# Expert tiles that begin with their switch and the rest part's up products, expert 0's rest part without a switch, and an earlier transpose of the last x2

### What does this kernel compute?

```python
def reference(q, k, v, ...):
    attn_out = _attn_ref(q, k, v)                       # 4 x 8 heads x 576 x 64, local and strided masks
    x = attn_out.transpose(0, 2, 1, 3).reshape(2304, 512)
    x = _moe_ref(x, w_in, w_out)                        # h = x @ w_in; g = h * sigmoid(1.702 h); g @ w_out
    return _moe2_ref(x, w_skip, w_gate, w1, w2)

def _moe2_ref(x, w_skip, w_gate, w1, w2):               # w1: 8 x 512 x 1024, w2: 8 x 1024 x 512
    do_compute = x @ w_skip > 0
    out = x.copy()
    xc = x[do_compute]
    logits = xc @ w_gate
    e_idx = np.argmax(logits, axis=1)
    gate_w = softmax(logits)[np.arange(len(xc)), e_idx]
    for e in range(8):
        mask = e_idx == e
        h = np.maximum(xc[mask] @ w1[e], 0.0)
        y[mask] = gate_w[mask, None] * (h @ w2[e])
    out[do_compute] = xc + y
    return out
```

### What does the change do?

In an expert tile the switch comes first instead of after the first half's up products (`e_up(t, p, 0)`), which move into its two branches, behind the rest part's up products. The transpose of the rest rows of tile t + 1 (`next_rest`) moves from the middle of tile t + 1's first up products to the end of tile t. The order in which ScalarE and VectorE split the next weights and serve the current tile changes with it, and for tile 1 the rest rows of tile 0 and 1 are written after two more chunks. Expert 0's rest part is always computed, without a switch and without the clearing of its PSUM banks. At the joint of the two layers the last `x2` is copied ahead of the split of expert 0's inputs, and transposed ahead of its first products.

```diff
@@ ScalarE
             all_tiles(act, tile)
+            copy_x2(NT - 1)
             xe_split_hi(0, 0)
-            copy_x2(NT - 1)
+            act.wait_ge(x2_transposed, NT * 2 * TJ - TJ)
+            nc.scalar.activation(x2T[:, 0, :, :], ph[0][:, :].rearrange("p (k t) -> p k t", t=P), ACT.Copy).then_inc(x2T_copied, TJ)
             act.wait_ge(x2_copied_a, NT)
             act.wait_ge(x2_copied_v, NT)
             for dst in (x2_dram, out):
                 act.dma_start(dst[N - TT:N, :].rearrange("(j p) d -> p j d", p=P), x2[:, :, :]).then_inc(last_x2_stored, 16)
-            act.wait_ge(x2_transposed, NT * 2 * TJ - TJ)
-            nc.scalar.activation(x2T[:, 0, :, :], ph[0][:, :].rearrange("p (k t) -> p k t", t=P), ACT.Copy).then_inc(x2T_copied, TJ)
+            copy_parts(NT - 1, px2[1])
+            relu(0, 0)
             expert_hi(0, 0, EARLY_CH)
-            relu(0, 0)
-            copy_parts(NT - 1, px2[1])
             expert_hi(0, 0, EARLY_CH + 1)
...
                 if is_first(t):
-                    relu_of_rest(t)
-                    xe_split_hi(t + 1, 1 - p)
-                    copy_hT_rest(t)
-                    second_hi(ECH - 2)
+                    relu_of_rest(0)
+                    copy_hT_rest(0)
+                    xe_split_hi(1, 1)
+                    copy_xe_rest(1, 1)
+                    second_hi(LATE[0])
                     act.wait_ge(rest_down_done, 1)
                     nc.scalar.activation(first_rest[:, :], py_rest, ACT.Copy).then_inc(first_rest_done, 1)
-                    second_hi(ECH - 1)
+                    relu(1, 0)
+                    for ch in LATE[1:]:
+                        second_hi(ch)
                     return
-                late = [] if isinstance(t, int) and t == 1 else list(LATE)
-                for ch in late[:1]:
-                    expert_hi(t, p, ch)
-                copy_xe_rest(t, p)
-                for ch in late[1:]:
-                    expert_hi(t, p, ch)
-                relu(t, 0)
-                relu_of_rest(t)
+                if is_second(t):
+                    relu_of_rest(t)
+                else:
+                    for ch in LATE:
+                        expert_hi(t, p, ch)
+                    relu_of_rest(t)
+                    relu(t, 0)
                 copy_hT_rest(t)
+                next_hi(0, 1, 2)
                 relu(t, 1)
-                next_hi(0)
                 split_h_hi(t, 0)
-                next_hi(1, 2, 3, 4)
+                next_hi(3, 4, 5)
                 split_h_hi(t, 1)
-                next_hi(5, 6, 7, 8)
+                next_hi(6, 7, 8, 9)
                 if more:
                     xe_split_hi(t + 1, 1 - p)
-                next_hi(*range(9, LATE[0]))
+                    copy_xe_rest(t + 1, 1 - p)
+                next_hi(*range(10, LATE[0]))
...
@@ VectorE
             all_tiles(dve, tile)
+            copy_x2(NT - 1)
             xe_split_lo(0, 0)
-            copy_x2(NT - 1)
-
...
-            nc.vector.memset(rest_bank[:, :], 0.0)
-            nc.vector.memset(rest_out[:, :], 0.0).then_inc(rest_cleared, 1)
...
                 if is_first(t):
-                    second_lo(ECH - 3)
                     main_rows()
-                    xe_split_lo(t + 1, 1 - p)
-                    second_lo(ECH - 2)
-                    second_lo(ECH - 1)
+                    xe_split_lo(1, 1)
+                    for ch in LATE:
+                        second_lo(ch)
                     return
-                second = isinstance(t, int) and t == 1
-                for ch in () if second else LATE:
+                for ch in () if is_second(t) else LATE:
                     expert_lo(t, p, ch)
-                next_lo(0)
+                next_lo(0, 1, 2)
                 split_h_lo(t, 0)
-                next_lo(1, 2)
-                if not second:
+                next_lo(3, 4)
+                if not is_second(t):
                     rest_rows(t, s, p)
-                next_lo(3, 4)
+                next_lo(5)
                 split_h_lo(t, 1)
-                if second:
+                next_lo(6, 7)
+                if is_second(t):
                     rest_rows(0, 0, 0)
-                next_lo(5, 6, 7)
-                if second:
                     rest_rows(t, s, p)
+                next_lo(8, 9)
                 if more:
                     xe_split_lo(t + 1, 1 - p)
-                next_lo(8, 9, 10, 11)
                 main_rows()
-                next_lo(*range(12, LATE[0]))
+                next_lo(*range(10, LATE[0]))
...
@@ TensorE
             def over_tile(t, p):
-                rest_up(t, p)
-                e_up(t, p, 1, range(KD // 2))
-                transpose_h_rest(t)
+                if is_second(t):
+                    e_up(t, p, 1, range(KD // 2))
+                    rest_up(t, p)
+                else:
+                    rest_up(t, p)
+                    e_up(t, p, 0)
+                    transpose_h_rest(t)
+                    e_up(t, p, 1, range(KD // 2))
+                e_up(t, p, 1, range(KD // 2, KD))
+                if is_second(t):
+                    transpose_h_rest(t)
+                transpose_h(t, 0)
+                rest_down(t, p)
+
+            def main_tile(t, p):
+                if is_second(t):
+                    e_up(t, p, 1, range(KD // 2))
+                rest_out_free(t)
+                idle(rest_out[:, QD:]).then_inc(rest_up_done, 1)
+                if not is_second(t):
+                    e_up(t, p, 0)
+                    e_up(t, p, 1, range(KD // 2))
+                pe.wait_ge(xe_rest_done, t + 1)
+                idle(rest_bank[:, P:]).then_inc(rest_transposed, 1)
+                pe.wait_ge(relu_rest_done, t + 1)
+                idle(rest_out).then_inc(rest_down_done, 1)
                 e_up(t, p, 1, range(KD // 2, KD))
                 transpose_h(t, 0)
-                rest_down(t, p)
...
             all_tiles(pe, tile)
+            down(NT - 1, FB - 1)
             pe.wait_ge(gathered[0], 16)
             transpose_main(0)
-            down(NT - 1, FB - 1)
-
-
-            e_up(0, 0, 0, range(2))
             for j in range(TJ):
                 pe.wait_ge((x2_copied_a, x2_copied_v)[j], NT)
                 for k in range(KD):
                     last = nc.tensor.transpose(ph[j][:, k * P:(k + 1) * P], x2[:, j, k * P:(k + 1) * P], ident[:, :])
                 last.then_inc(x2_transposed, TJ)
-            e_up(0, 0, 0, range(2, KD))
+            e_up(0, 0, 0, range(2))
             pe.wait_ge(x2T_copied, (NT - 1) * 2 * TJ + TJ)
             pe.wait_ge(last_x2T_copied, 1)
             gate_parts(px2[1])
-            e_up(0, 0, 1, range(1))
+            e_up(0, 0, 0, range(2, KD))
             gate_logits(NT - 1, px2[1])
-            e_up(0, 0, 1, range(1, 2))
+            e_up(0, 0, 1, range(2))
             transpose_h(0, 0)
             e_up(0, 0, 1, range(2, KD - 1))
             gate_ranks(NT - 1, px2[1])
@@ -1820,40 +1828,23 @@
             list_late(0)
             e_down(0, 0, 0, 0, range(2, FPO))
             list_late(1)
-            e_down(0, 0, 0, 1, range(FPO - 1))
+            e_down(0, 0, 0, 1, range(FPO - 2))
             pe.wait_ge(gathered_rest[0], 16)
-            pe.wait_ge(rest_cleared, 1)
             transpose_rest(0)
+            e_down(0, 0, 0, 1, range(FPO - 2, FPO - 1))
+            rest_up(0, 0)
+            next_main(1, 1, 0)
             e_down(0, 0, 0, 1, range(FPO - 1, FPO))
-
-            def first_rest_part(p):
-                pe.wait_ge(over_done, 1)
-                over = over_of(0)
-                with pe.If(over > 0):
-                    rest_up(0, p)
-                    next_main(1, 1 - p, 0)
-                    transpose_h_rest(0)
-                    rest_down(0, p)
-                with pe.Else():
-                    idle(rest_out[:, QD:]).then_inc(rest_up_done, 1)
-                    pe.wait_ge(xe_rest_done, 1)
-                    idle(rest_bank[:, P:]).then_inc(rest_transposed, 1)
-                    next_main(1, 1 - p, 0)
-                    pe.wait_ge(relu_rest_done, 1)
-                    idle(rest_out).then_inc(rest_down_done, 1)
-
-            def over_of(t):
-                flag = over_i[0:1, t:t + 1] if isinstance(t, int) and t < E else meta[0:1, bass.ds(t + (2 * T1 - E), 1)]
-                return pe.value_load(flag, min_val=0, max_val=1)
+            transpose_h_rest(0)
+            next_rest(1, 1, 0)
+            rest_down(0, 0)
+            e_up(1, 1, 0)
 
             def routed_tile(s, p, t, more=True):
                 if is_first(t):
-                    first_rest_part(p)
+                    pe.wait_ge(over_done, 1)
                     return
                 over = over_of(t)
-                e_up(t, p, 0, range(KD // 2))
-                next_rest(t, p, s)
-                e_up(t, p, 0, range(KD // 2, KD))
                 with pe.If(over > 0):
                     over_tile(t, p)
                 with pe.Else():
@@ -1864,6 +1855,7 @@
```

(36 more changed lines are left out.)

### Where does the old version spend its time?

One profiled execution on the slowest core, in us unless ns is written; L12 is line 12 of the kernel. 1 busy time (PEld: TensorE's weight loads), 2 busy tenths in 40 slices (PEclk: granted clock), 3 DMA queues, 4 the chain that ended last, 5 costly groups with the idle time before them and its releaser, 6 DMA issues.

```text
span 686.8 us, 13695 instructions
## 1 busy us (share of the span) xinstructions
PE 647.2 (94%) x4787; PEld 539.3 (79%) x4792; DVE 363.7 (53%) x1331; ACT 351.1 (51%) x1010; POOL 160.2 (23%) x210
## 2 busy tenths in 40 slices
PE   8899999999999999999999999999989689888964
PEld 4578888888888889989899889898876466667753
DVE  3867865555455534334344253344777266677661
ACT  4877866655655533333323333334554266666661
POOL 3456511231223102001001010010031536443421
PEclk9999999999999999999999999999999989998999
DMA  6657834323421271200201102002232728776650
GB/s 211 187 173 235 258 113 168 96 88 104 140 76 41 80 235 60 93 1 11 83 1 51 41 0 92 0 0 94 91 109 99 218 77 276 253 241 226 229 190 14
DMA packets 45285, 81.61 MB, mean 119 GB/s; under 512 B 6720, under 2 KB 10816, under 8 KB 45216
## 3 DMA queue, kind: packets, MB, share of 16 engines
q1 hardware_dynamic: 41232, 75.01, 33.2%
q0 software_dynamic: 3440, 4.67, 2.4%
q10 hardware_dynamic: 544, 1.05, 0.4%
HBM read 64.54 MB, written 16.94 MB: 119 GB/s over the span
## 4 chain that ended last, share of the span: by engine, by line
PE 66%; issue 11%; DVE 9%; DMA 7%; POOL 3%; ACT 2%; SPq 0%; POOLq 0%; DVEq 0%
PE ph L1562 24%; PE px L1575 24%; DMA more_raw<-we 4%; DVE w_lo L1130 4%; PE pe_h L1675 3%; PE pscore L1512 3%; PE ptrans L1521 3%; PE pctx L1534 2%; PE py L1695 2%; PE px L1788 1%; POOL slot_table L766 1%; POOL probs L758 1%; DMA w_raw<-we 1%; PE ph L1586 1%; DMA slot_table<-slot_row,slot_i 1%
## 5 line engine op out<-in xcount | busy, mean ns | idle before, releaser
L1562 PE MATMUL ph<-x_hi,w_hi 128*128 128x256 f32 x576 | 165.9, 288 | 0.4 <-DVE x_lo L1191 0.4
L1562 PE MATMUL ph<-x_lo,w_hi 128*128 128x256 f32 x576 | 160.4, 278 | 0.0
L1562 PE MATMUL ph<-x_hi,w_lo 128*128 128x256 f32 x576 | 160.2, 278 | 0.0
L1288 DVE SCALAR_TENSOR_TENSOR gated<-gated,ph 128x256 f32<-128x256 f32 x144 | 60.5, 420 | 181.4 <-ACT gated L1007 181.4
L1575 PE MATMUL px<-w_hi,g_hi 128*128 128x512 f32 x288 | 117.8, 409 | 1.0 <-DVE g_lo L1297 1.0
L1562 PEld LDWEIGHTS ph<-x_hi,w_hi 128*128 128x128 f32 x576 | 108.2, 188 | 7.6 <-issue 3.3
L1575 PE MATMUL px<-w_hi,g_lo 128*128 128x512 f32 x288 | 113.6, 394 | 0.0
L1575 PE MATMUL px<-w_lo,g_hi 128*128 128x512 f32 x288 | 113.0, 392 | 0.0
L1562 PEld LDWEIGHTS ph<-x_lo,w_hi 128*128 128x128 f32 x576 | 108.7, 189 | 3.7
L1562 PEld LDWEIGHTS ph<-x_hi,w_lo 128*128 128x128 f32 x576 | 108.6, 188 | 0.0
L1007 ACT ACTIVATE gated<-ph 128x256 f32<-128x256 f32 x144 | 54.9, 381 | 94.3 <-PE ph L1562 94.3
(11 more groups left out here) (232 smaller groups left out, 977.0 us busy)
## 6 DMA issues: line engine op xcount, KB each, us to landing
more_raw<-we SPq DMA_DIRECT2D x84, 256.0 KB, 7.1
w_raw<-wf SPq DMA_DIRECT2D x32, 256.0 KB, 4.5
w_raw<-we SPq DMA_DIRECT2D x28, 256.0 KB, 4.3
vs<-vw SPq DMA_DIRECT2D x16, 384.0 KB, 3.3
qs<-qT SPq DMA_DIRECT2D x16, 288.0 KB, 3.8
ks<-kT SPq DMA_DIRECT2D x16, 288.0 KB, 4.4
xT_dram<-x_stage SPq DMA_DIRECT2D x16, 288.0 KB, 3.1
x_lo<-xT_dram SPq DMA_DIRECT2D x8, 512.0 KB, 3.9
```

Of the source, the lines that this page charges most:

```text
L1288: nc.vector.scalar_tensor_tensor(gated[s % 2][:, :], gated[s % 2][:, :], 1.0, ph[s % 2][:, 0:TT], ALU.add, ALU.mult).then_inc(gated_done, 1)
L1562: last = nc.tensor.matmul(ph[f % 2][:, 0:TT], up_w(w, k, f), x[p][:, k, :], start=(at == 0 and n == 0), stop=(at == KD - 1 and n == 2))
```

### How long did it take before?

| | before |
|---|---|
| median of three runs | 686.01 us (684.76 to 687.24) |
| profiled execution, its own time | 688.44 us |
| profiled execution, span | 686.8 us |
| granted TensorE clock, mean | 0.985 |
| TensorE busy | 647.2 us (94%) |
| TensorE busy in 540 to 560 us | 14.21 of 20 us, clock 0.83 |
| TensorE busy in 600 to 620 us | 17.54 of 20 us, clock 0.97 |
| DMA share in 600 to 620 us | 0.76, 257 GB/s |

### Faster or slower?

Change in run time: +0.69%.

| | before | changed |
|---|---|---|
| median | 689.46 us (20 runs, 684.76 to 693.6) | 694.33 us (20 runs, 691.11 to 698.83) |
| ratio to before, 95% interval | | 1.0069 (1.0049 to 1.0089) |
| span of the profiled execution | 686.8 us | 692.0 us |
| granted TensorE clock, mean | 0.985 | 0.984 |
| DMA share in the time of tile 3 | 0.82, 266 GB/s | 0.92, 304 GB/s |

The change makes the kernel slower by 0.7%, about 4.9 us. (Over 20 runs the kernel before has a median 3.5 us above that of its first three; only the ratio counts.)

What follows compares the result with a forecast made beforehand. TensorE was taken to set the pace, held once in most expert tiles by the low half of h. Terms -6.6 - 1.6 + 4.0 + 2.0 = -2.2 us gave 683.8 us, 8 times in 10 between 679.3 and 688.7 us.

Steps and rivals of the forecast that it cites:

- The waits for the low part of h: Most expert tiles: earlier weight loads remove nearly all of 5.8 us in four TensorE waits, plus about 1 us of clock.
- Jumps of the switch: Later tiles without a rest part: taken switches, no longer covered by first up products, add 1 us each, 2.0 us.
- the strongest way to a slower kernel: Both later switches exposed at 3.8 us, gather stall lowers clock for 1 us: 690.4 us; slower by over 0.3% given 0.21.
- the joint of the layers: Between the layers: waits of 1.1 us (cleared banks) and 1.5 us (gathered rows) go, new gap about 1 us; net 1.6 removed.
- Tile 1 would wait for the gather of tile 2's rest rows: End of tile 1: rest rows written 1.3 us later, their gather needed earlier than before; about 4.0 us added.
- the rival case: Slower-kernel case: two later switches fully exposed at 3.8 us, 1 us of lowered clock at the gather stall; 690.4 us.

### Why was the prediction wrong?

The forecast was 683.8 us from a base of 686.01 us, 2.2 us faster; measured were 694.33 us against 689.46 us, a ratio of 1.0069, 4.9 us slower. The main cause is that in tiles 5 and 7 jumps of TensorE across the long branch with the rest part, which the first up products of a tile had covered, stand exposed at the tile's start: these two tiles grew by 6.8 us. A second loss is a gather that tile 1 now waits for, 4.7 us. With the two branches in the other order the changed kernel took 682.0 us, 12.3 us less; the same swap in the kernel before gave 3.7 us. The difference of 8.6 us is known only to some 5.6 us either way by the intervals of the ratios, but in the profiled executions 6.7 us of it lie in the stretch from tile 4 to tile 7's first down product. (The base was low as well: over 20 runs the kernel before has 689.46 us. The comparison with the forecast is made in differences, which this does not touch.)

- **The waits for the low part of h would go, and about 1 us of lowered clock with one of them (6.6 us): right.** TensorE's waits for `h_lo` fell from 5.8 us to 0.5 us. The rest part's up products, which release the weight loads, come first in the tile, and in tile 3 the loads were issued 2.0 us after its start instead of 5.1 us, 3.1 us earlier where the forecast had 2.8 us. Tiles 3 and 4 together took 35.0 instead of 40.9 us, tile 6 18.8 instead of 19.5 us, 6.6 us in all. The early loads are also what the new order of splits needs: with the first up products back ahead of the switch the kernel took 705.69 us, as ScalarE then waited for chunks ahead of work that TensorE needed.

- **Jumps of the switch would cost tiles 5 and 7 about 1 us each (2.0 us): the step that failed.** Tile 5 stood 3.2 us and grew by 3.2 us; the stall at tile 7's start grew from 3.5 to 5.8 us, and the tile up to its first down product by 3.6 us. That is 6.8 us, 4.8 more than put down, and 4.8 us are most of the 7 us by which the sum missed. The 1 us was no reading of a row. The row there was, a jump that showed 3.8 us in tile 1, told the right size: in the kernel before and the changed one the exposed jumps without another switch ahead measured 3.2 to 4.4 us. That jump also had twelve up products ahead of it, so such products were no sure cover. The forecast named this as the strongest way to a slower kernel, both jumps exposed in full and 1 us of clock, 4.4 us slower than before, and that is close to the 4.9 us that came. The mechanism is the one that was seen; that the size is so near is partly luck, as that sum still held 1.6 us for the joint of the layers, of which 0.3 us came.

- **What is dear is the jump across the long branch, not any taken jump.** With the branches swapped, the tiles with a rest part take a jump across the short branch, and the starts of tiles 3, 4 and 6 show no stall. The flag is read there in the same way, so its read is not the cost. The jump across the long branch then follows 24 up products in tiles 5 and 7, and the wait ahead of the down products stayed at 1.6 and 1.5 us; in tile 1, where it follows 12, that wait grew from 1.5 to 4.3 us. The Trainium skill, in "Runtime: NRT & Kernel Launch", section "Instruction fetch mechanics", says that instructions are fetched ahead in sequence and that a taken branch whose target lies outside the two pages at hand has to fetch it by DMA before the engine goes on. The trace agrees as far as it goes: stalls of 3.2 to 5.8 us for the far target, none to be seen for the near one, and in tile 1 a stall of 4.35 us between the two instructions of one idle product, six up products into the branch, where the program has nothing to wait for. That the time is spent on a fetch was not isolated, nor was the place of the code in memory varied apart from the order of the branches.

- **Tile 1 would wait for the gather of tile 2's rest rows, about 4.0 us: right in kind, too small.** The wait was 4.7 us. (The forecast put the rest rows' writing 1.3 us later and does not say how it comes from there to 4.0 us; they were written at 559.84 instead of 559.10, 0.7 us later.) Around it the granted clock was 0.67, and the products behind it took 2.0 us more than the same ones in tile 3. With the rest rows of tile 0 written ahead of tile 1's first low part of h the wait went, and the kernel took 687.4 us, 6.9 us less by the medians and 5.7 us by the ratios. The term left out what a wait of this length does to the clock, though the rival case put it at 1 us. The same holds for the jumps: from tile 7's stall to its first down products the granted clock was 0.80, and with the branches swapped 1.00; the same products behind the stalls of tiles 5 and 7 took 4.4 us less in all.

- **The joint of the layers would give 1.6 us: it gave 0.3 us.** The waits for the cleared banks (1.1 us) and for the gathered rows (1.5 us) went, but tile 1's first product came at 539.36 instead of 539.67. New waits of 0.2 to 0.6 us took their place along the gate: for the copy of `x2`, for the split of expert 0's inputs, for the chosen experts and for `h_lo`. And the 1.5 us were not a fixed cost: with only the branches swapped in the kernel before, which does not touch the joint, that wait was 0.3 us in its profiled execution.

- **The parts add up to the loss.** Between the profiled executions the stretch up to tile 3 grew by 4.9 us, with the wait for the gather in it, and tiles 5 and 7 by 6.8 us; tiles 3, 4 and 6 gained 6.6 us. That makes 5.1 us, against 4.9 us in the medians, so fuller DMA rings or the new order of splits need not be called on for a loss: tile 3 became shorter at a DMA share of 0.92 instead of 0.82. With both edits at once, the rest rows of tile 0 written early and the branches swapped, the kernel took 680.47 us, a ratio of 0.9855. The two savings did not simply add up, since the early rest rows held VectorE for slots that had not landed yet, and TensorE waited 6.2 us for `h_lo`.

### What carries over to other kernels?

Ask of every data-dependent switch what work is queued ahead of it: a jump across a long branch showed nothing behind enough queued products, and at the head of a stage cost 3 to 4 us and slower products behind it. Twelve up products were enough in tiles 5 and 7 and not in tile 1, so look at each place. Put the short branch first, so that the far jump comes at its end behind that branch's own work; here that was worth 12.3 us in the changed kernel and 3.7 us in the kernel before, though in tile 1 some 4 us of wait were still to be seen at the end of the short branch. When a forecast takes cover away from a cost that is seen exposed elsewhere in the trace, the exposed figure is the one to enter, with the slower products behind the wait.

### What did the runs show of the hardware that was not expected?

A stall after a taken jump need not stand at the jump. In tile 1 of the changed kernel TensorE ran six up products of the branch and half of an idle product, and then stood 4.35 us between that product's two instructions; with the rest rows written early it did the same for 4.39 us.

A wait of 4.7 us cost more than itself: the clock granted around it was 0.67, six down products and the rest part's up products behind it took 2.0 us more than in tile 3, and writing the rest rows early gave back 6.9 us by the medians (5.7 us by the ratios, to about 3 us).

Small stores landed late when they were issued behind weight loads. GpSimd stores the last tile's slots and then waits for them before it reads them back. In the kernel before it read them at once, its stores having gone out ahead of the weight loads of expert 2 (first issued at 536.00):

```profile
534.48 0.99 POOL L766 DMA_INDIRECT slot_table<-slot_row,slot_i  x1 [0.30 <-issue]
535.77 0.97 POOL L844 DMA_INDIRECT out<-rows,first_main  x1 [0.30 <-issue]
537.21 0.59 POOL L800 DMA_DIRECT2D gather_slots<-slot_table  x1 [0.47 <-issue]
```

In the changed kernel the loads were first issued at 535.21 and the stores came after:

```profile
537.00 0.99 POOL L769 DMA_INDIRECT slot_table<-slot_row,slot_i  x1 [0.31 <-issue]
538.30 0.97 POOL L847 DMA_INDIRECT out<-rows,first_main  x1 [0.30 <-issue]
544.75 0.59 POOL L803 DMA_DIRECT2D gather_slots<-slot_table  x1 [5.48 <-DMA slot_table<-slot_row,slot_i]
```

The read came 7.5 us later, of which 2.5 us is the later store and 5.0 us the longer wait. That the loads delayed the stores is read from this order alone; no run took them apart. It did not set tile 1's wait for the gather in the changed kernel, since the rest rows written early at 552.78 already had their slots. In the kernel with both edits it held tile 1 in another way: VectorE waited for these slots until 552.17, and TensorE behind it for `h_lo`.
